# RWKV attention, gated projection and routed experts in one launch: the attention's small matmuls split over column halves and quadrants of the array, and the experts' products reordered

## What was changed

Stage 2 splits each of its matmuls by output tokens or by heads into matmuls with 64 weight columns. `r` times the state becomes 64x64 matmuls, one per head and half of the tokens; the state `Z` loses its zero blocks. Even heads' results go to bank `BC` and odd heads' to `BB`, and DVE adds them to the bonus in two instructions; stage 1 waits for that before it writes `BB` again. `logit_columns` is split in the same way. In the experts, `hidden` and `output` run the two products of the high part first and wait for the low part only behind them. The matmuls that stand between the two parts of the kernel are split too.

```diff
@@ -168,13 +168,15 @@
         slot_row, slot_buf, slot_need = (int_room[:, TAB * i:TAB * (i + 1)] for i in range(3))
         start_i = int_room[:, 3 * TAB:3 * TAB + E]
         last_i = int_room[:, 3 * TAB + E:3 * TAB + E + 1]
-        toks = Z[:, :, :, :].rearrange("p q a d -> p (q a d)").bitcast(I32)[:, 0:SLOTS + 1]
+        toks = Z[:, :, :].rearrange("p q d -> p (q d)").bitcast(I32)[:, 0:SLOTS + 1]
         over = table_room[:, 0:E * NT].rearrange("p (e k) -> p e k", e=E)
 
         ps = ctx.enter_context(nc.psum_tensor("ps", [P, 8, 512], F32))
 
         BG, BV, BX, BA, BB, BC = (0, 2), (1, 3), 4, 5, 6, 7
         BX2 = (BX, BV[0], BX)
+        HALVES = (slice(0, HP), slice(HP, P))
+        BY = (BC, BB)
 
         BH, BT, BO, BI = (0, 1), 2, 4, 5
 
@@ -875,22 +877,21 @@
                 elif stage == 2:
                     dve.wait_ge(y_psum, T + 1)
                     dve.wait_ge(bonus_ready, T + 1)
-                    ve.tensor_tensor(y[:, :], ps[:, BC, 0:DM], bonus[:, :, :].rearrange("p h d -> p (h d)"),
-                                     ALU.add).then_inc(y_ready, 1)
+                    for two in range(2):
+                        ins = ve.tensor_tensor(bonus[:, two:H:2, :], ps[:, BY[two], 0:PAIRS * D].rearrange("p (q d) -> p q d", q=PAIRS),
+                                               bonus[:, two:H:2, :], ALU.add)
+                    ins.then_inc(y_ready, 1)
                     if c < TPB - 1:
 
                         dve.wait_ge(z_psum, b * (TPB - 1) + (c + 1))
-                        for two in range(2):
-                            q = slice(HP * two, HP * (two + 1))
-                            kv = ps[q, BA, 0:PAIRS * 2 * D].rearrange("p (q x) -> p q x", q=PAIRS)[:, :, D * two:D * (two + 1)]
-                            if c == 0:
-                                ins = ve.tensor_copy(Z[q, :, two, :], kv)
-                            else:
-                                ins = ve.tensor_tensor(Z[q, :, two, :], kv, Z[q, :, two, :], ALU.add)
+                        kv = ps[:, BA, 0:PAIRS * D].rearrange("p (q x) -> p q x", q=PAIRS)
+                        if c == 0:
+                            ins = ve.tensor_copy(Z[:, :, :], kv)
+                        else:
+                            ins = ve.tensor_tensor(Z[:, :, :], kv, Z[:, :, :], ALU.add)
                         ins.then_inc(z_step, 1)
                         dve.wait_ge(z_step, b * (TPB - 1) + (c + 1))
-                        both = Z[:, :, :, :].rearrange("p q a d -> p q (a d)")
-                        ve.tensor_tensor(both, both, w128.unsqueeze(2).to_broadcast([P, PAIRS, 2 * D]),
+                        ve.tensor_tensor(Z[:, :, :], Z[:, :, :], w128.unsqueeze(2).to_broadcast([P, PAIRS, D]),
                                          ALU.mult).then_inc(z_ready, 1)
                 else:
                     dve.wait_ge(xhi_ready, T + 1)
@@ -1156,6 +1157,8 @@
 
                 if stage == 1:
                     pe.wait_ge(rk_scaled, T + 1)
+                    if not start:
+                        pe.wait_ge(y_ready, T)
                     free_bank()
 
                     for h in range(H):
@@ -1172,21 +1175,21 @@
                     for h in (*range(0, H, 2), *range(1, H, 2)):
                         if h == 1:
                             pe.wait_ge(masked_odd, T + 1)
-                        ins = te.matmul(ps[:, BC, h * D:(h + 1) * D], A[:, h, :], v_t[:, h, :],
-                                        start=(h == 0), stop=(h == H - 1 and c == 0), skip_group_check=True)
+                        for part in HALVES:
+                            ins = te.matmul(ps[part, BY[h % 2], h // 2 * D:(h // 2 + 1) * D], A[:, h, part], v_t[:, h, :],
+                                            start=(h < 2), stop=(h >= H - 2 and c == 0), skip_group_check=True)
                     if c > 0:
                         for q in range(PAIRS):
-                            ins = te.matmul(ps[:, BC, 2 * q * D:2 * (q + 1) * D], rT[:, q, :],
-                                            Z[:, q, :, :].rearrange("p a d -> p (a d)"),
-                                            start=False, stop=(q == PAIRS - 1), skip_group_check=True)
+                            for two, t in ((0, 0), (1, 1), (0, 1), (1, 0)):
+                                rows, part = HALVES[two], HALVES[t]
+                                ins = te.matmul(ps[part, BY[two], q * D:(q + 1) * D], rT[rows, q, part], Z[rows, q, :],
+                                                start=False, stop=(q == PAIRS - 1), skip_group_check=True)
                     ins.then_inc(y_psum, 1)
                     pe.wait_ge(k_tok_ready, T + 1)
                     if c < TPB - 1:
-                        for q in range(PAIRS):
-                            ins = te.matmul(ps[:, BA, q * 2 * D:(q + 1) * 2 * D],
-                                            k_tok[:, 2 * q:2 * q + 2, :].rearrange("p h d -> p (h d)"),
-                                            v_t[:, 2 * q:2 * q + 2, :].rearrange("p h d -> p (h d)"),
-                                            start=True, stop=True)
+                        for h in range(H):
+                            ins = te.matmul(ps[HALVES[h % 2], BA, h // 2 * D:(h // 2 + 1) * D], k_tok[:, h, :],
+                                            v_t[:, h, :], start=True, stop=True)
                         ins.then_inc(z_psum, 1)
                 elif stage == 3:
                     pe.wait_ge(y_ready, T + 1)
@@ -1197,8 +1200,9 @@
             def logit_columns(c):
                 pe.wait_ge(wo_copied, c + 1)
                 for q in range(KC):
-                    ins = te.matmul(ps[:, BX, c * E:(c + 1) * E], gate[:, c % 2, q * P:(q + 1) * P],
-                                    enT[:, q, :], start=(q == 0), stop=(q == KC - 1))
+                    for part in HALVES:
+                        ins = te.matmul(ps[part, BX, c * E:(c + 1) * E], gate[:, c % 2, q * P:(q + 1) * P][:, part],
+                                        enT[:, q, :], start=(q == 0), stop=(q == KC - 1))
                 ins.then_inc(wo_logit, 1)
 
             def rank(G, i, ahead):
@@ -1268,14 +1272,12 @@
                 for _ in range(n):
                     te.matmul(ps[:, bank, 2 * P:3 * P], ident[:, :], ident[:, :], start=True, stop=True)
 
-            def keep_clock_halves(n):
-
-                for rows, wide in ((None, D), (HP, D), (HP, HP)):
-                    for i in range(n):
-                        low = slice(HP * (i % 2), HP * (i % 2) + HP)
-                        k_rows = slice(0, P) if rows is None else slice(HP * (1 - i % 2), HP * (2 - i % 2))
-                        te.matmul(ps[low, BT + i % 2, 2 * P:2 * P + wide], ident[k_rows, 0:HP], ident[k_rows, 0:wide],
-                                  start=True, stop=True)
+            def keep_clock_quarters(n, wide):
+
+                for i in range(n):
+                    across, down = i % 2, (i // 2 + i) % 2
+                    te.matmul(ps[HALVES[across], BT + down, 2 * P:2 * P + wide], ident[HALVES[down], 0:HP],
+                              ident[HALVES[down], 0:wide], start=True, stop=True)
 
             pe.wait_ge(consts, 3)
             keep_clock(BC, 9)
@@ -1328,10 +1330,12 @@
                 need = 1 if first else pe.value_load(at(slot_need, j), min_val=1, max_val=E)
                 buf = 0 if first else pe.value_load(at(slot_buf, j), min_val=0, max_val=EW)
                 pe.wait_ge(w1_ready, need)
-                pe.wait_ge(exlo_ready, j + 1)
+                pe.wait_ge(exhi_ready, j + 1)
                 for q in range(2):
-                    for c in range(KC):
-                        for m, (x, o) in enumerate(((ex_hi, E_1H), (ex_hi, E_1L), (ex_lo, E_1H))):
+                    for m, (x, o) in enumerate(((ex_hi, E_1H), (ex_hi, E_1L), (ex_lo, E_1H))):
+                        if q == 0 and m == 2:
+                            pe.wait_ge(exlo_ready, j + 1)
+                        for c in range(KC):
                             ins = te.matmul(ps[:, BH[q], :], x[:, c, :],
                                             columns(buf, o + c * EF + q * 512, 512),
                                             start=(c == 0 and m == 0), stop=(c == KC - 1 and m == 2))
@@ -1342,12 +1346,14 @@
                 buf = pe.value_load(at(slot_buf, j), min_val=0, max_val=EW)
                 pe.wait_ge(o_copied, j + 1)
                 pe.wait_ge(w2_ready, need)
-                for c in range(EC):
-                    if c % (EC // 2) == 0:
-                        pe.wait_ge(ehlo_ready, j * 2 + (c // (EC // 2) + 1))
-                    for m, (h, o) in enumerate(((eh_hi, E_2H), (eh_hi, E_2L), (eh_lo, E_2H))):
-                        ins = te.matmul(ps[:, BO, 0:DM], h[:, c, :], columns(buf, o + c * DM, DM),
-                                        start=(c == 0 and m == 0), stop=(c == EC - 1 and m == 2))
```

(19 more changed lines are left out.)

## What the kernel has to compute

```python
# batch 4, heads 8, tokens 768, head dimension 48; d_model 384
for t in range(S):                                   # attention
    kt, vt, rt = k[:, :, t], v[:, :, t], r[:, :, t]
    cur = einsum('bhd,bhe->bhde', u[None] * kt, vt)
    y[:, :, t] = einsum('bhd,bhde->bhe', rt, state + cur)
    state = w[None, :, :, None] * state + einsum('bhd,bhe->bhde', kt, vt)
x = y as [3072, 384]
x = (1 / (1 + exp(-(x @ w_gate))) * (x @ w_val)) @ w_out     # hidden width 1536
logits = norm(x) @ norm(expert_emb).T / tau                  # 8 experts
e = argmax(logits);  g = softmax(logits)[e]
out = g * (relu(x @ w1[e]) @ w2[e])                          # hidden width 1024
```

## Baseline

| | before |
|---|---|
| time, median of 3 | 946.24 us (935.59 to 947.97) |
| profiled execution, its own time | 943.88 us |
| its span | 942.1 us |
| PE busy | 910.0 us (97%), 5644 matmul records |
| DVE, ACT, POOL busy | 444.4, 303.6, 425.4 us |
| mean granted PE clock | 0.964 |
| chain that ended last, by engine | PE 88%, issue 4%, DVE 3% |

### One profiled run, no edit

The page is one execution under the profiler, slowest core; times in us unless marked ns, Lnnn a source line. Parts: engine busy times, 40 slices in busy tenths (PEclk is TensorE's granted clock), DMA queues, the critical chain, the costliest instruction groups (busy, mean ns, idle before and its releaser), DMA issues.

```text
span 942.1 us, 17516 instructions
## 1 busy us (share of the span) xinstructions
PE 910.0 (97%) x5644; PEld 870.6 (92%) x5645; DVE 444.4 (47%) x997; ACT 303.6 (32%) x622; POOL 425.4 (45%) x453
## 2 busy tenths in 40 slices
PE   7999999998999998999999999998999999999995
PEld 7999999997999998899999999998799989899994
DVE  5454535545435445544544544248457366375100
ACT  1242223222223223222222322351444454445451
POOL 4344514514434433441641641325557465655553
PEclk7559999999999999999999999999999999999998
DMA  9413212211211220221211211024534344344110
GB/s 286 143 51 102 65 38 68 65 31 45 71 56 42 65 63 29 63 63 34 73 49 48 74 42 43 17 68 131 172 109 151 124 129 148 110 135 155 59 41 20
DMA packets 72557, 77.16 MB, mean 82 GB/s; under 512 B 5336, under 2 KB 69792, under 8 KB 72496
## 3 DMA queue, kind: packets, MB, share of 16 engines
q1 hardware_dynamic: 59776, 55.86, 19.2%
q10 hardware_dynamic: 8784, 9.26, 3.3%
q0 software_dynamic: 3936, 11.23, 3.2%
HBM read 65.11 MB, written 12.01 MB: 82 GB/s over the span
## 4 chain that ended last, share of the span: by engine, by line
PE 88%; issue 4%; DVE 3%; POOL 2%; ACT 1%; DMA 1%; POOLq 0%; DVEq 0%; ACTq 0%; SPq 0%
PE ps L1230 30%; PE ps L1247 14%; PE ps L1349 13%; PE ps L1335 11%; PE ps L1175 5%; PE ps L1163 3%; PE ps L1356 2%; PE ps L1186 2%; PE ps L1179 2%; PE ps L1200 1%; PE ps L1269 1%; PE ps L1317 1%; PE ps L1194 1%; PE ps L1301 1%; DVE kT L863 1%
## 5 line engine op out<-in xcount | busy, mean ns | idle before, releaser
L1230 PE MATMUL ps<-x_groups,weights 128*128 128x384 f32 x1728 | 318.0, 339 | 5.2 <-issue 5.2
L1230 PEld LDWEIGHTS ps<-x_groups,weights 128*128 128x128 f32 x1728 | 300.2, 189 | 8.0 <-issue 5.6
L557 POOL TENSOR_TENSOR hT<-gate,hT 128x384 fp32r<-128x384 f32 x96 | 103.2, 1077 | 180.7 <-ACT hT L695 180.7
L1247 PE MATMUL ps<-weights,hT 128*128 128x392 f32 x864 | 160.3, 344 | 0.0
L1247 PEld LDWEIGHTS ps<-weights,hT 128*128 128x128 f32 x864 | 152.6, 188 | 0.0
L1349 PE MATMUL ps<-weights,hT 128*128 x672 | 125.3, 341 | 4.2 <-POOL hT L647 4.1
L1335 PE MATMUL ps<-weights,x_groups 128*128 (+1 forms) x504 | 121.8, 395 | 1.8 <-POOL x_groups L625 1.6
L1349 PEld LDWEIGHTS ps<-weights,hT 128*128 128x128 f32 x672 | 116.9, 190 | 5.1 <-issue 5.1
L1003 DVE TENSOR_TENSOR gate<-ps,gate 128x384 f32<-128x384 f32 x96 | 53.5, 557 | 143.2 <-PE ps L1230 137.5
L1335 PEld LDWEIGHTS ps<-weights,x_groups 128*128 128x128 f32 x504 | 92.6, 188 | 20.1 <-issue 2.3
L989 DVE CAST weights<-staged 128x768 fp32r<-128x768 f32 x56 | 52.4, 936 | 90.1 <-PE ps L1335 53.6
(11 more groups left out here) (177 smaller groups left out, 1060.5 us busy)
## 6 DMA issues: line engine op xcount, KB each, us to landing
staged<-in_moe_w SPq DMA_DIRECT2D x60, 384.0 KB, 3.3
r_in<-routed ACTq DMA_DIRECT2D x30, 192.5 KB, 2.4
rk_raw<-in_rt SPq DMA_DIRECT2D x21, 256.0 KB, 3.0
rk_raw<-in_kt SPq DMA_DIRECT2D x21, 256.0 KB, 3.8
r_in<-in_r SPq DMA_DIRECT2D x21, 192.0 KB, 2.4
k_in<-in_k SPq DMA_DIRECT2D x21, 192.0 KB, 2.5
v_in<-in_v SPq DMA_DIRECT2D x21, 192.0 KB, 2.4
first_raw<-in_moe_w_out SPq DMA_DIRECT2D x6, 384.0 KB, 11.5
```

The source lines that it names most:

```text
L557: g.tensor_tensor(hT_lo[:, f, :], gate[:, f % 2, :], hT_hi[:, f, :].bitcast(F32), ALU.subtract).then_inc(hlo_ready, 1)
L1230: ins = te.matmul(ps[:, bank[f % 2], 0:GT], wt[:, c, fs], x[:, half, c, :], start=(c == 0 and m == 0), stop=(c == KC - 1 and m == 2))
L1247: ins = te.matmul(ps[:, BX2[i], 0:XW], h[:, f, ts], wt[:, f, :], start=(f == 0 and m == 0), stop=(f == FC - 1 and m == 2))
```

## Expected

PE was taken to bound the kernel wherever the change acts. Gains of 16 + 6 + 1 + 2 + 4 + 4 = 33 us gave 913 us, with a range of 897 to 930 us.

## Measured

The kernel now needs 3.8% less time.

| | before | after |
|---|---|---|
| time, median of 4 runs each | 941.29 us (935.59 to 947.97) | 905.87 us (905.29 to 906.41) |
| ratio | | 0.962, 95% interval 0.954 to 0.970 |
| profiled execution, its span | 942.1 us | 903.6 us |
| first matmul of the first hidden step, from the span's start | 68.95 us | 55.13 us |
| from there to the end | 873.1 us | 848.5 us |

The account below looks back on a forecast made before the run.

Parts of the forecast that it names:

- the experts' new order: In the experts, reordered products take back at most the waits for the low parts, 4.1 and 1.6 us; 4 us counted.
- That PE bounds the kernel and what stage 2 saves comes off the end: Stage 2: PE is busy for 97% of the span and the next hidden step follows at once, so savings shorten the total.
- A times v, 16 us forecast at 33 ns a record: Stage 2: 16 records in 1.71 us become 32 in 1.05 us, saving 0.66 us on each of 24 tiles.
- k times v, 6 us forecast: Stage 2: 8 records in 0.83 us become 16 in 0.53 us, saving 0.30 us on each of 20 tiles.
- r times the state, a gain of 1 us forecast: Stage 2, 20 tiles: 32 records at 33 ns would lose 2 us, overlapping quadrants gain up to 8; 1 us gain taken.
- the better case (up to 8 us): r times the state in stage 2: if four quadrants overlap better than two, it gains up to 8 us.
- The first tiles, 2 us: The first tiles run at half clock and give some 2 us more.
- the logits, 4 us: Logit columns: 72 full-width records take 13.6 us; halved they save about 5 us, of which 4 are counted.
- The way to end slower: Granted clock stays low longer or drops in attention steps; 35 us more lower clock plus switch waits bring 967 us; chance 0.04.

## Review

### Why the prediction was right, and which terms were mis-sized

The forecast was 913 us, a gain of 33 us from 946 us, in a range of 897 to 930 us. Measured was 905.9 us from 941.3 us, a ratio of 0.962 (0.954 to 0.970). That the total came so near is in part luck: by the traces the three split products gave 30.7 us where 25 us were counted, while 3.5 us went back in the hidden steps and the experts' new order gave less than its 4 us.

**The main cause.** Float32 matmuls of 64 weight columns that alternate between the halves or quadrants of TensorE's array (in stage 2 of the attention: A times v, r times the state, k times v) overlap. With the very same split matmuls issued one half after the other the kernel took 933.55 us instead of 905.87 us, and the three products of stage 2 took 69.0 us behind the opening, as much as unsplit (67.0 us), where alternation brought them to 43.3 us. The starts of the records show a round: a record on the same part of the array followed 58 ns after the last with 64 weight columns and 112 ns after it with 128, and a round held one record, two halves or four quadrants, which started 7 ns apart. No run separates the weight loads from the products in this. The Trainium skill, TensorEngine Tiling (Array Packing), section Key Properties, says that different tiles can execute weight loads and matmuls in parallel; that experiment agrees. The Trainium skill gives in the same page, section Theoretical Speedup, up to 2x for a dimension of at most 64; here a wide record of A times v took 107 ns and its two halves 66 ns, 1.6x.

**That PE bounds the kernel and what stage 2 saves comes off the end** held. The opening is the stretch before the first hidden step. Behind it the three products fell by 23.7 us against a second trace of the kernel before, and the whole by 23.2 us. Small parts went the other way: the stretches of the hidden steps grew by 3.5 us, most of it because PE waited 2.9 us for DVE's decayed `rT` before the scores, for 0.2 us (3.7 us in the first trace, in two single waits).

**A times v, 16 us forecast at 33 ns a record,** measured: 33 ns a record and 13.9 us behind the opening, with 3.8 us in it. Splitting it alone in the old kernel cut it from 36.0 to 22.4 us behind the opening and the time to 922.1 us, a ratio of 0.988. With the halves in a row the records took 43 ns on average; that is no cheaper load, since on one half they started every 58 ns, but overlap where one half's run met the next.

**k times v, 6 us forecast,** measured: 4.3 us behind the opening (37 ns a record) and 2.2 us in it.

**r times the state, a gain of 1 us forecast, was the mis-sized term.** The price of 33 ns was read from identity matmuls that mixed column halves and two diagonal quadrants; four quadrants in turn took 19 ns a record, and the line fell from 16.6 to 11.0 us behind the opening and from 2.7 to 1.7 us in it, 6.6 us. Matmuls on two row halves of full width, which drop the zero blocks as well, took 64 ns a record and 18.4 us, more than the kernel before: the kernel took 915.0 us with them, as their rounds held two records and took 112 ns. The forecast had named the better case (up to 8 us) and given it too little weight.

**The first tiles, 2 us, and the logits, 4 us, in the opening.** The opening became 7.9 us shorter against one trace of before and 13.8 us against the other. Counting 4 us for the logits was loose, as half of their 13.6 us would be 6.8 us. Their split took 4.0 us off the busy time of their records (11.6 us without it, 7.6 us with it); without it the kernel took 909.1 us, 3.2 us more, but the opening was only 0.7 us longer in the trace. What the forecast lacked is that the opening's clock differs from one execution of the same program to the next: in the kernel before it stood at 0.50 (1.2 GHz) from 17.5 to 65.3 us in one trace, and from 17.7 to 34.8 and again from 48.5 to 69.0 us in the other, which ended its opening 6.0 us earlier. These two spans differ by 7.4 us, of which 6.0 us lie in the opening. The starting point of 946 us was high, likely for the same reason: 24 later runs of the same kernel had medians of 936.2 (17 runs) and 939.0 us (7 runs). The Trainium skill, TensorE: Matmul & The Clock Gate, section What's actually happening, says that the number of matmuls that a kernel runs at the lower clock varies from run to run; the two traces agree, with 51.5 and 35.0 us at the lower clock before the first hidden step.

In the traces of all six kernels with A times v split, the one with that part alone among them, the clock was 0.96 to 1.00 between 22 and 26 us; in the two traces of the old kernel it was 0.50 there. The opening took 52.9 to 56.1 us in the six and 63.0 and 68.9 us in the two. That the split also brings the clock back early is thus likely, but these are single traces, and why it should was not shown. The early clock came as well with the logits at full width and with one half in a row, so neither the logits' split nor the alternation is needed for it.

**The experts' order, counted at 4 us,** was worth less: with the old order alone put back the kernel took 908.6 us, 2.7 us more, and PE idled 4.9 us ahead of the two products for 3.5 us, which explains 1.4 us of it.

**The way to end slower, a clock that stays low with split matmuls,** did not come: the mean granted clock was 0.964 and 0.968 in the two traces before and 0.976 after. Its 967 us was not worked out from rows either: between the two traces before, 16.5 us more at the lower clock went with 6.0 us more of opening.

### What to carry to other kernels

Where stationary and moving sides are small and PE is the bottleneck, split the stationary side over the halves or quadrants of the array, and issue the pieces so that neighbours never share one: the order was worth 28 us here, the split without it almost nothing. Price a tile shape from records with the same packing; a price of two halves is not one of four quadrants. With so few moving columns count rounds: 58 ns with 64 weight columns (48 moving), 112 ns with 128 (48 or 96 moving), whether a round holds one record, two or four. Where an opening runs in and out of half clock, take a second trace of the kernel before, or the gain is read off against chance.

### What the runs showed of the hardware

Quadrants of 64x64 in turn started every 19 ns on average (32 records in 0.61 us; four within 20 ns, then the next four 58 ns after), column halves in turn every 33 ns (37 ns for k times v), row halves of full width every 64 ns, full-width records with 48 moving columns every 107 ns, all float32 at full clock. The Trainium skill, TensorE: Matmul & The Clock Gate, section Wait — 56ns, not 53.3ns?, says that start-to-start never drops below about 25 ns; the 19 ns measured here across quadrants are below it, and the measurement decides. On one and the same half or at full width, records started 58 ns (64 weight columns) and 112 ns (128 weight columns) apart. A busy PE did not by itself bring the clock back: in one trace of the kernel before the granted clock stood at 0.50 (1.2 GHz) from 20 to 60 us, with PE busy for all 40 us.
